# Linear attention by blocks of 64 tokens instead of 128, on four 64x64 quarters of the TensorE array

### What is the reference?

```python
# q, k, v: 2 batches, 8 heads, 768 tokens, head size 64; float32
block = 64
Dmask = where(rel >= 0, lam ** rel, 0.0)           # rel = i - j inside a block
lam_pow = lam ** (pos + 1); lam_block = lam ** block; rev_pow = lam ** (block - 1 - pos)
for b in range(nb):
    intra = (qb @ kb.T * Dmask) @ vb               # inside the block
    inter = (qb * lam_pow) @ kv_state              # from the state
    out[:, :, sl] = intra + inter
    kv_state = lam_block * kv_state + (kb * rev_pow).T @ vb
x = moe(x); x = moe2(x)        # silu(x wg) * (x wv) @ w_out, then the chosen expert
```

### What was edited?

A tile of 128 tokens is treated as two blocks of 64. The state is also formed in the middle of a tile (`middle`), the state and its faded copy are 128 x 64 for a pair of heads (no zeros), and every attention product has 64 rows, 64 columns of weights and 64 moving columns. The scores have two banks in all and no longer two for each parity of tiles, the attended tokens two banks for each parity (one for each block), and the new parts of the state one bank for each block. The queries are scaled for the first tiles too, and the tables of decay are made for 64 positions.

```diff
+        pt = [sb(f"pt{i}", [P, 2, NPAIR, D], F32, region1) for i in range(2)]
+        state = [sb(f"state{b}", [P, NPAIR, D], F32, region1) for b in range(B)]
+        middle = [sb(f"middle{b}", [P, NPAIR, D], F32, region1) for b in range(B)]
...
-        S_BANK, O_BANK, K_BANK = (0, 4), (2, 6), (3, 7)
+        S_BANK, O_BANK, K_BANK = 0, (2, 6), (4, 5)
...
 def scores(n):
+                if n:
+                    pe.wait_ge(pt_ready, n)
+                for a in range(NPAIR):
+                    for kb in range(2):
+                        for z in range(2):
+                            last = mm(bank[block_part(kb), S_BANK + z, a * D:(a + 1) * D],
+                                      kt[z * D:(z + 1) * D, a, block_part(kb)], qt[z * D:(z + 1) * D, a, block_part(kb)],
+                                      start=True, stop=True)
...
+            def from_state(n, qb):
+                if qb:
+                    pe.wait_ge(middle_ready, n + 1)
+                else:
+                    pe.wait_ge(state_ready, n - 1)
+                pe.wait_ge(qs_ready, n + 1)
...
+                given = (state, middle)[qb][n % 2]
                 for a in range(NPAIR):
                     for z in range(2):
                         part = slice(z * D, (z + 1) * D)
-                        last = mm(bank[part, O_BANK[n % 2], a * CH:(a + 1) * CH], state[n % 2][:, a, part],
-                                  qs[n % 2][:, a, :], start=(a == 0), stop=False, skip_group_check=True)
+                        last = mm(bank[part, O_BANK[n % 2] + qb, a * D:(a + 1) * D], given[part, a, :],
+                                  qs[n % 2][part, a, block_part(qb)], start=(a == 0), stop=False,
+                                  skip_group_check=True)
...
 def to_state(n):
+                blocks = [(n, 1)] if 0 <= n < LAST_STATE else []
+                if n + 1 < NT:
+                    blocks.append((n + 1, 0))
...
+                        pe.wait_ge(kd_ready, n + 1)
+                        pe.wait_ge(middle_ready, n + 1)
...
+                        for m, kb in blocks:
+                            last = mm(bank[z * D:(z + 1) * D, K_BANK[kb], a * D:(a + 1) * D],
+                                      kd[m % 2][block_part(kb), h, :],
+                                      att_part(m % 4, 3)[block_part(kb), h * D:(h + 1) * D], start=True, stop=True)
...
 def within(n):
+                for a in range(NPAIR):
+                    for kb in range(2):
+                        for z in range(2):
+                            h = 2 * a + z
+                            last = mm(bank[z * D:(z + 1) * D, O_BANK[n % 2] + kb, a * D:(a + 1) * D],
+                                      v[block_part(kb), h * D:(h + 1) * D], pt[n % 2][block_part(kb), z, a, :],
+                                      start=(n < B and kb == 0 and a == 0), stop=True, skip_group_check=True)
...
             for n in range(NT):
-                if n >= 2:
-                    from_state(n)
-                if 1 <= n < LAST_STATE:
+                if n >= B:
+                    from_state(n, 0)
+                from_state(n, 1)
+                if 1 <= n < NT - 1:
+                    scores(n + 1)
+                within(n)
+                if n + 1 < NT:
                     to_state(n)
-                for m in (n + 1,) if 1 <= n < PAIRED else (n + 1, n + 2) if n >= PAIRED and n % 2 else ():
-                    if m < NT:
-                        scores(m)
-                within(n)
...
 # VectorE
             def weigh(n):
                 if n >= 2:
                     dve.wait_ge(o_ready, n - 1)
...
+                dve.wait_ge(scores_ready, n + 1)
+                V.tensor_tensor(pt[n % 2][:, :, :, :],
+                                bank[:, S_BANK:S_BANK + 2, 0:NPAIR * D].rearrange("p z (a i) -> p z a i", a=NPAIR),
+                                decay[:, :, :, :], ALU.mult).then_inc(pt_ready, 1)
...
+            def first_block(n):
+
+                new = bank[:, K_BANK[0], 0:NPAIR * D].rearrange("p (a d) -> p a d", a=NPAIR)
                 dve.wait_ge(kv_ready, n + 1)
...
+                    V.tensor_tensor(middle[n % 2][:, :, :], new, state[n % 2][:, :, :],
+                                    ALU.add).then_inc(middle_ready, 1)
...
+            def second_block(n):
+
+                dve.wait_ge(kv_ready, n + 2)
+                dve.wait_ge(faded_ready, n + 1)
+                V.tensor_tensor(state[n % 2][:, :, :],
+                                bank[:, K_BANK[1], 0:NPAIR * D].rearrange("p (a d) -> p a d", a=NPAIR),
+                                faded[n % 2][:, :, :], ALU.add).then_inc(state_ready, 1)
...
+            weigh(0)
+            first_block(0)
             for n in range(NT):
-                weigh(n)
+                if n + 1 < NT:
+                    weigh(n + 1)
...
-                if n >= 1:
+                if n:
                     tokens_low(n - 1)
-                if 1 <= n < LAST_STATE:
-                    add_state(n)
+                if n + 1 < NT:
+                    first_block(n + 1)
+                if n < LAST_STATE:
+                    second_block(n)
```

More of the change, by code:

```diff
@@ L159, in bass_linear_attention_mlp_moe @@
         tri = sb("tri", [P, P], F32, region1)
+        tri_block = sb("tri_block", [P, D], F32, region1)
         hot_low = sb("hot_low", [P, RB], F32, region1)
@@ L163, in bass_linear_attention_mlp_moe @@
         diag_high = sb("diag_high", [P, H, P // RB], F32, region1)
+        inverse = sb("inverse", [P, H, 1], F32, region1)
         row_low = sb("row_low", [P, H], F32, region1)
@@ L168, in bass_linear_attention_mlp_moe @@
         key_decay = sb("key_decay", [P, H, 1], F32, region1)
-        scaled = sb("scaled", [P, 2, NPAIR, CH], F32, region1)
-        decay = sb("decay", [P, 2, NPAIR, CH], F32, region1)
+        scaled = sb("scaled", [P, 2, NPAIR, D], F32, region1)
+        decay = sb("decay", [P, 2, NPAIR, D], F32, region1)
         qs = [sb(f"qs{i}", [P, NPAIR, CH], F32, region1) for i in range(2)]
         kd = [sb(f"kd{i}", [P, H, D], F32, region1) for i in range(2)]
-        pt = [[sb(f"pt{i}_{z}", [P, NPAIR, CH], F32, region1) for z in range(2)] for i in range(2)]
-        state = [sb(f"state{b}", [P, NPAIR, P], F32, region1) for b in range(B)]
-        faded = [sb(f"faded{b}", [P, NPAIR, P], F32, region1) for b in range(B)]
+        pt = [sb(f"pt{i}", [P, 2, NPAIR, D], F32, region1) for i in range(2)]
+        state = [sb(f"state{b}", [P, NPAIR, D], F32, region1) for b in range(B)]
+        middle = [sb(f"middle{b}", [P, NPAIR, D], F32, region1) for b in range(B)]
+        faded = [sb(f"faded{b}", [P, NPAIR, D], F32, region1) for b in range(B)]
         region1.close()
@@ L269, in bass_linear_attention_mlp_moe @@
         inter_done = sem("inter_done")
+        middle_ready = sem("middle_ready")
         state_ready = sem("state_ready")
@@ L278, in bass_linear_attention_mlp_moe @@
         first_low = sem("first_low")
-        scaled_act = sem("scaled_act")
+        tri_ready = sem("tri_ready")
+        inverse_ready = sem("inverse_ready")
         mwh_ready = sem("mwh_ready")
@@ L367, in att_part, with attended, by_block @@
             return stage[s][:, part * DM:(part + 1) * DM]
+        def attended(n):
+            return bank[:, O_BANK[n % 2]:O_BANK[n % 2] + 2, 0:NPAIR * D]
+        def by_block(v):
+            return v.rearrange("p a (b i) -> p b a i", b=2)
         def token_cols(n):
@@ L502, in _ @@
                 sp.wait_ge(scores_ready, n - 3)
-                if n >= 6:
-                    sp.wait_ge(qs_ready, n - 5)
+                sp.wait_ge(qs_ready, n - 3)
                 keys_and_queries_in(n % 4, n)
@@ L508, in _ @@
                         sp.dma_start(flat(h), mlp_w[0][:, h * GT:(h + 1) * GT]).then_inc(first_halves[h], 16)
-                sp.wait_ge(o_ready, n - 3)
+                sp.wait_ge(kv_ready, n - 2)
                 rows_in(n % 4, n)
@@ L537, in load_held @@
                 sp.dma_start(out_rows(slot), mlp_w[j][:, GV:MW]).then_inc(landed[slot], 16)
-            sp.wait_ge(o_ready, NT - 3)
+            sp.wait_ge(kv_ready, NT - 2)
             sp.dma_start(out_rows(0), mlp_w[0][:, GV:MW]).then_inc(landed[0], 16)
@@ L649, in _ @@
                                     pattern=[[1, P]], channel_multiplier=-1).then_inc(pool_setup, 1)
-            for b in range(B):
-                nc.gpsimd.memset(state[b][:, :, :], 0.0).then_inc(pool_setup, 1)
             pool.wait_ge(lam_landed, 16)
@@ L661, in _ @@
             pool.wait_ge(pair_step, 8)
-            pool.wait_ge(pool_setup, 6)
             def keys(n):
@@ L666, in keys @@
                 pool.wait_ge(kv_landed[s], n // 4 * 16 + 16)
-                pool.wait_ge(tables_ready, 2)
+                pool.wait_ge(key_ready, 2)
                 if n >= 2:
-                    pool.wait_ge(kv_ready, n - 1)
+                    pool.wait_ge(kv_ready, n)
                 nc.gpsimd.tensor_tensor(
@@ L678, in queries @@
```

(173 more changed lines are left out.)

8 lines of the change are left out of this document (3 added, 5 removed).

### Where does the old version spend its time?

One profiled execution on the slowest core, in us unless ns is written; L12 is line 12 of the kernel. 1 busy time (PEld: TensorE's weight loads), 2 busy tenths in 40 slices (PEclk: granted clock), 3 DMA queues, 4 the chain that ended last, 5 costly groups with the idle time before them and its releaser, 6 DMA issues.

```text
span 523.7 us, 8533 instructions
## 1 busy us (share of the span) xinstructions
PE 513.3 (98%) x3199; PEld 437.5 (84%) x3199; DVE 368.3 (70%) x622; ACT 251.2 (48%) x433; POOL 70.5 (13%) x86
## 2 busy tenths in 40 slices
PE   8999999999999999999999999999999999999995
PEld 7998888888888887887888888678989999999994
DVE  7889998795865647954766676566778687786820
ACT  4754464635453424432424544476455555555511
POOL 5852000000000000010000020044131120301001
PEclk9999999999999999999999999999999999999998
DMA  8995134213130304647254556158998989986011
GB/s 281 393 321 216 38 124 161 97 64 122 40 120 22 105 16 141 221 136 255 81 153 138 205 191 250 67 174 252 325 327 277 286 272 289 273 291 201 0 29 36
DMA packets 37095, 91.58 MB, mean 175 GB/s; under 512 B 7494, under 2 KB 17734, under 8 KB 33470
## 3 DMA queue, kind: packets, MB, share of 16 engines
q1 hardware_dynamic: 28062, 77.61, 44.4%
q0 software_dynamic: 3712, 11.30, 7.4%
q10 hardware_dynamic: 5280, 2.13, 1.6%
HBM read 78.58 MB, written 13.34 MB: 176 GB/s over the span
## 4 chain that ended last, share of the span: by engine, by line
PE 94%; DVE 1%; DMA 1%; ACT 1%; issue 1%; SPq 0%; POOLq 0%; POOL 0%
PE bank L1021 18%; PE bank L946 17%; PE bank L1235 14%; PE bank L954 13%; PE bank L1245 12%; PE bank L978 6%; PE bank L1169 2%; PE bank L904 2%; PE bank L866 2%; PE bank L1150 2%; PE bank L877 2%; DMA stages<-attn_in 1%; PE bank L1276 1%; PE bank L893 1%; ACT x L1321 1%
## 5 line engine op out<-in xcount | busy, mean ns | idle before, releaser
L1709 DVE TENSOR_TENSOR ewl<-stages,ewh 128x1024 fp32r<-128x1024 f32 x50 | 60.7, 1222 | 12.8 <-ACT ewh L1321 12.7
L1245 PE MATMUL bank<-ewh,eh 128*128 128x512 f32 x192 | 59.7, 392 | 1.0 <-DVE eh L2221 1.0
L1321 ACT ACTIVATE ewh<-stages 128x1024 fp32r<-128x1024 f32 x50 | 52.1, 1052 | 0.3 <-DMA stages<-expert_w 0.3
L1654 ACT ACTIVATE eh<-bank 128x240 fp32r<-128x240 f32 x48 | 17.9, 372 | 52.8 <-PE bank L1235 52.5
L708 POOL DMA_DIRECT2D stages<-expert_w x8 | 4.6, 576 | 256.7 <-DVE more_hl L1709 182.8
L1245 PE MATMUL bank<-ewl,eh 128*128 128x512 f32 x96 | 37.9, 395 | 0.0
L1245 PEld LDWEIGHTS bank<-ewh,eh 128*128 128x128 f32 x192 | 32.8, 189 | 5.7 <-DVE eh L2221 1.5
L1235 PEld LDWEIGHTS bank<-exh,ewh 128*128 128x128 f32 x224 | 33.1, 188 | 4.2
L1235 PE MATMUL bank<-exl,ewh 128*128 128x240 f32 x224 | 34.6, 277 | 0.0
L946 PE MATMUL bank<-xh,gvh 128*128 128x512 f32 x128 | 34.4, 391 | 0.0
L946 PE MATMUL bank<-xl,gvh 128*128 128x512 f32 x128 | 34.2, 389 | 0.0
(11 more groups left out here) (296 smaller groups left out, 1193.1 us busy)
## 6 DMA issues: line engine op xcount, KB each, us to landing
stages<-expert_w SPq DMA_DIRECT2D x21, 1024.0 KB, 8.8
stages<-mlp_w SPq DMA_DIRECT2D x23, 768.0 KB, 4.5
stages<-attn_in SPq DMA_DIRECT2D x18, 512.0 KB, 7.2
stage<-expert_w SPq DMA_DIRECT2D x7, 1024.0 KB, 9.8
stages<-expert_w POOLq DMA_DIRECT2D x8, 512.0 KB, 5.7
stages<-mlp_w SPq DMA_DIRECT2D x13, 256.0 KB, 4.0
stage<-attn_in SPq DMA_DIRECT2D x6, 512.0 KB, 7.8
held<-c SPq DMA_DIRECT2D x12, 256.0 KB, 2.0
```

The source lines that it names most:

```text
L1245: last = mm(bank[:, Y_BANK + t, 0:DM], (ehh, ehl)[z][f % 2][:, t * P:(t + 1) * P], expert_bufs(par)[w][:, f, KD * P:], start=(f == 0 and n ...
L1321: return nc.scalar.activation(dst, src, ACT.Copy)
L1654: nc.scalar.activation(slots(ehh[f % 2]), hidden_psum(f), ACT.Relu).then_inc(ehh_ready, 1)
L1709: V.tensor_tensor(dst, src, high.bitcast(F32), ALU.subtract).then_inc(inc, 1)
```

### How long did it take before?

| what | value |
|---|---|
| median of 3 runs | 525.8 us |
| the profiled execution's own span | 523.7 us |
| TensorE (PE) busy | 513.3 us, 98% |
| VectorE busy | 368.3 us, 70% |
| ScalarE busy | 251.2 us, 48% |
| GpSimd busy | 70.5 us, 13% |
| share of TensorE in the chain that ended last | 94% |
| attention on that chain | first scores at 8.58 us, gate products from 46.54 us |

### What was expected?

TensorE bounds the attention at 3.44 us a tile, then transfers and VectorE at 2.8 to 2.9; 6 us over eleven tiles, less about 1 at the start and some 2.5 at the end, counted as 2.5: 523.3 us, range 519.0 to 529.5.

### Faster or slower?

The kernel now needs 3.6% more time.

The kernel after takes 544.79 us (median of 4 runs, 543.68 to 546.09) against 525.94 us for the kernel before in the same comparison: ratio 1.0359, interval 1.0328 to 1.0390. It is slower by about 19 us. The profiled execution spans 543.0 us.

What follows compares the result with a forecast made beforehand.

Steps and rivals of the forecast that it cites:

- a floor of 29 ns for each: Rival, attention on TensorE: 128 instructions at 29 ns make 3.7 us a tile, time near 530 us; slower by over 1%: 0.15.
- The quarters: Attention products on TensorE: four quarters side by side make scores, products with v and to the state about 0.46 us each.
- The pace of a tile: Attention: VectorE's loop through the middle state (weighing 0.69, low part alike, two additions of 0.42, a wait), near 2.8 us.
- Transfers and GpSimd: Attention: transfers stand next, share 0.99 at 371 GB/s, 1 MB a tile in about 2.8 us; GpSimd busy 5.02 of 6 us.
- Passed on whole: From attention to the end: the counted gain of 2.5 us reaches the TensorE-bound rest unchanged, giving 523.3 us.

### Why was the prediction wrong?

Forecast was 523.3 us, no change by 1%, from 2.8 to 2.9 us a tile; measured were 544.8 us and 4.8 us a tile (the products with v of the first tile start at 12.09 us, those of the twelfth at 64.99, eleven tiles). The MLP's gate products, the first work behind the attention, started 19.15 us later than before (65.69 against 46.54 us), and that is the whole loss.

**Main cause: TensorE's instructions come too late.** Cutting products into 64x64 pieces doubles the matmuls and weight loads of a tile from 128 to 256. They are brought in blocks of 16 KB, 256 instructions of which about 250 are matmuls and weight loads and the rest waits, and after every block, or every second one, TensorE stands still in the middle of a group until the next block has come: seven holes of 0.86 to 3.98 us, 12.8 us in all on the path. With the same columns on the same quarters in half as many instructions, the gate products started at 48.31 us instead of 65.69 us, and the time was 527.5 us: 17.4 of the 19.15 us lost belong to the number of instructions, with the slower clock behind the holes, which went with them. This step was missing from the forecast: I costed instructions by the columns they take and put their supply at nothing. The only risk I priced was a floor of 29 ns for each, with a time near 530 us; that had the right direction, but the floor isn't there (28 score instructions of 64 columns ended within 0.41 us, 15 ns each). The rate over a block is what has a limit. The kernel before had two tiles for such a block, 6.9 us, for what now is needed in one of 2.5 to 3.1 us (the tiles without a hole in the runs with half the instructions).

**What a block takes.** With the later tiles' transfers cut to a sixty-fourth and VectorE's low part (`xl`, what the rounding of the attended tokens leaves) made ahead of its weighing, a block came every 4 us and the gate products started at 55.91 us, 9.4 us later than before the change. With the full transfers it was one in 5 us. So the fetch is too slow for this stream by itself, and the attention's own transfers make it slower still: taking them away alone won 8.8 us, the clock's share included. The packets' times take the 4 us apart: 1.2 to 1.7 us from TensorE's first instruction of a block to the start of the next block's packet, 0.9 to 1.4 us for the packet, and 1.2 to 1.5 us from its end until TensorE goes on. With the full transfers the first of the three grew to 2.9 to 4.8 us in four blocks, and the packet ran no longer. In the kernel before, from 11 to 37 us, the packets also started 2.3 to 3.3 us after a block was begun, but TensorE used up a block in 6.3 to 6.7 us, and so hid it.

**The clock.** Behind the three longest holes, or still in them, TensorE ran for stretches at 1.2 GHz (granted 0.50 to 0.72 over 6 us), a cost that I had not thought of. With half the instructions it stayed at full speed (0.999). How much of the 19 us it makes by itself wasn't measured.

**The quarters: right.** I had put 0.46 us a tile for each group of products on four quarters. With half the instructions, and so 128 columns each, sixteen products with v took 0.44 us; on two parts of the array sixteen instructions of 128 columns had taken 0.87 us.

**The pace of a tile: a wrong loop.** I named VectorE's loop through the middle state (weighing, low part, two additions to the state), near 2.8 us. The loop that closed first was another: the products from the state wait until the low part of the tile two before has been taken out of the same banks, and VectorE makes it only after weighing the next tile's scores. With half the instructions that loop set 3.1 us a tile, and the gain was gone even there (48.31 against 46.54 us). Moving the low part ahead brought a tile to 2.51 us where no hole fell, under the forecast, but the time stayed at 1.0023 of before (interval 1.0007 to 1.0040): its trace shows holes of 1.67 and 0.92 us again, a granted clock of 0.63 to 0.80 over the first tiles, and VectorE's sums of the turned tokens on the path at the end; what each took was not measured. With all the instructions the same move started the gate products 2.8 us earlier and lowered the median by 1.5 us, which is not clear of the noise: TensorE then waited longer at its next block (2.74 us where it was 2.05).

**Transfers and GpSimd: not the limit by their own work.** I expected the transfers to stand next at 2.8 us a tile. From 20 to 26 us their share fell from 0.99 to 0.56 and GpSimd's busy time from 5.02 to 1.96 of 6 us: both waited for TensorE (the transfers' issue for its products to the state, 31.4 us in all). What the transfers cost, they cost by holding up the instructions.

**Passed on whole: right.** I had said that what the attention wins or loses reaches the end unchanged. From the start of the gate products to the end it was 477.2 us before and 477.3 us after.

### What carries over to other kernels?

Cutting a product into smaller pieces is paid in instructions as well as in columns: count matmuls and weight loads, divide by the time they are to run in, and compare with what the stream has borne elsewhere in the same trace (here 250 in 6.3 to 6.7 us was fine, 250 in about 3 us was not; even in the run with half the instructions blocks that TensorE used up in 5.6 to 5.7 us ended in holes of 1.1 and 1.2 us). Idle time in the middle of a group that nothing explains, at a fixed number of instructions, is the sign; moving other waits about then mostly makes the holes longer. Where pieces are wanted, let one instruction cover more columns. The run that did so here gave odd pairs of heads the wrong weights: it shows the cause and is no kernel to take over, and a correct one with fewer instructions was not tried.

### What did the runs show of the hardware that I had not expected?

- A block of 16 KB of TensorE's instructions came every 4 us with little other traffic and every 5 us under the attention's transfers, although the packet itself ran for about 1 us. The packet started 1.2 us or more after TensorE had begun the block before, and 2.9 to 4.8 us after where the transfers' share was 0.76 to 0.97.
- Waits that are already met are not free on TensorE: 1234 more instructions, all of them such waits, made the kernel before 111.9 us slower, 0.09 us each, the clock's fall to 0.941 included.
- In the kernel after, the holes of 2.05, 2.38 and 3.98 us were followed by stretches at 1.2 GHz, and with half the instructions holes of about 1 us were not. The length of a hole alone doesn't decide it: with all the instructions and VectorE's low part made earlier one of 2.52 us was not followed by one (granted 1.00 from 27.83 to 37.09 us), and with half the instructions and the low part made earlier one of 1.67 us was (0.72 from 26 to 32 us).
